# A fused attention, routing and two-layer kernel: expert 0's fixed-weight halves, search visits and waits re-placed, last products ordered by bank

### What is the reference?

```python
# attention: per head a decayed state, y[t] = q[t] @ state
state = f[:, :, t, :, None] * state + np.einsum('bhd,bhe->bhde', k[:, :, t], v[:, :, t])
y[:, :, t] = np.einsum('bhd,bhde->bhe', q[:, :, t], state)
# x: 3072 tokens x 384. Routing: 8 experts, 384 tokens each, taken greedily by logit
logits = x @ w_gate
order = np.argsort(-logits.flatten())     # a token goes to the first expert with room
# expert e on its 384 tokens: w1[e] is 384x1024, w2[e] is 1024x384
out[mask] = np.maximum(x[mask] @ w1[e], 0.0) @ w2[e]
# the fixed layer on all tokens: w_in is 384x2048, w_out is 2048x384
h = out @ w_in
g = np.where(h > 0.0, h, np.exp(np.minimum(h, 0.0)) - 1.0)
return g @ w_out
```

### What does the change do?

It changes expert 0 and the end. GpSimd makes 11 of the 12 blocks of w_in_low during the first search and the twelfth after the gathers; each tile of `h` is then followed by two rows of w_out_low. An indirect DMA with zero indices runs ahead of the first real gather. VectorE makes the first piece of w2_low before the compares of the next search, and `y` waits for w2's pieces one by one. The visits during expert 0 come later in the order, most by one step. While the first rows are gathered, TensorE runs products that nobody reads (16, and 2 between the turns). For the last expert, VectorE takes the last two tiles' subtractions, and the last two `o` steps run bank by bank, so that each bank is copied and stored on its own.

```diff
--- before.py
+++ after.py
@@ -774,6 +774,7 @@
     RING = 4
     LAG = 3
     CATCH_UP = 8
+    HELPED = 2
     PIECES = 3
     FAR = 1e30
     with ExitStack() as ctx:
@@ -864,6 +865,8 @@
         fixed_lower = sem("fixed_lower")
         gathered = [sem(f"gathered{i}") for i in range(TT)]
         rows_asked = sem("rows_asked")
+        rows_tried = sem("rows_tried")
+        ids_zeroed = sem("ids_zeroed")
         pool_turn = sem("pool_turn")
         pe_turn = sem("pe_turn")
         load_turn = sem("load_turn")
@@ -884,10 +887,12 @@
         lo_made = sem("lo_made")
         used = sem("used")
         o_read = sem("o_read")
+        o_done = sem("o_done")
         stored = sem("stored")
 
         OPENED = 7
-        FIXED = 2 * (MI // 4)
+        FIXED = KD * (MI // 4)
+        EARLY_FIXED = FIXED - 1
 
         def order(start, routing, last):
 
@@ -907,8 +912,8 @@
             if last:
                 visits = {("h", 5): 0, ("h", 6): 1, ("y", 4): 2, ("g01", 0): 3}
             elif start:
-                visits = {("h", 1): 0, ("y", 0): 1, ("h", 5): 2, ("y", 2): 3, ("y", 3): 4, ("h", 7): 5, ("y", 5): 6, ("y", 6): 7,
-                          ("g01", 0): 8, ("g", 2): 9, ("o", 0): 10, ("o", 1): 11, ("o", 2): 12, ("o", 4): 13}
+                visits = {("h", 3): 0, ("h", 4): 1, ("y", 2): 2, ("h", 6): 3, ("h", 7): 4, ("y", 4): 5, ("y", 6): 6, ("y", 7): 7,
+                          ("g", 2): 8, ("g", 3): 9, ("o", 1): 10, ("o", 2): 11, ("o", 3): 12, ("o", 5): 13}
             else:
                 visits = {("h", 0): 0, ("h", 1): 1, ("y", 0): 2, ("h", 4): 3, ("h", 5): 4, ("y", 2): 5, ("y", 3): 6, ("h", 7): 7,
                           ("y", 5): 8, ("y", 6): 9, ("g01", 0): 10, ("g", 3): 11, ("o", 0): 12, ("o", 2): 13}
@@ -964,10 +969,11 @@
                                              in_offset=bass.IndirectOffsetOnAxis(ap=ids[slot][:, t:t + 1], axis=0),
                                              bounds_check=tokens - 1).then_inc(gathered[t], 16)
 
-            def store(k, slot):
-                pool.wait_ge(o_read, k * TT + TT)
-                pool.sem_inc(pool_turn, 1)
+            def store(k, slot, apart=False):
                 for t in range(TT):
+                    if apart or t == 0:
+                        pool.wait_ge(o_read, k * TT + (t + 1 if apart else TT))
+                        pool.sem_inc(pool_turn, 1)
                     nc.gpsimd.indirect_dma_start(out=out[:, :], out_offset=bass.IndirectOffsetOnAxis(ap=ids[slot][:, t:t + 1], axis=0),
                                                  in_=o_rows[t][:], in_offset=None,
                                                  bounds_check=tokens - 1).then_inc(stored, 16)
@@ -981,31 +987,29 @@
                 pool.sem_inc(pool_turn, 1)
                 nc.gpsimd.tensor_tensor(t_lo[n % RING][:], whole[n % 3][:], t_hi[n % RING][:], ALU.subtract).then_inc(lo_made, 1)
 
-            def split_fixed(n):
-
-                if n < 2:
-                    half = slice(n * MI * P // 2, (n + 1) * MI * P // 2)
-                    for c in range(half.start, half.stop, 4 * P):
-                        some = slice(c, c + 4 * P)
-                        ins = nc.gpsimd.tensor_tensor(w_in_low[:, KD - 1, some], w_in_raw[:, KD - 1, some], w_in_hi[:, KD - 1, some], ALU.subtract)
-                    ins.then_inc(fixed_lower, 1)
-                else:
-                    rows = slice((n - 2) * MI // 4, (n - 1) * MI // 4)
-                    pool.wait_ge(w_out_upper, n - 1)
-                    for row in range(rows.start, rows.stop):
-                        ins = nc.gpsimd.tensor_tensor(w_out_low[:, row, :], w_out_raw[:, row, :], w_out_hi[:, row, :], ALU.subtract)
-                    ins.then_inc(fixed_lower, 1)
+            def lower_w_in(n):
+
+                piece, c = n // (MI // 4), n % (MI // 4) * 4 * P
+                some = slice(c, c + 4 * P)
+                pool.wait_ge(w_in_upper, piece + 1)
+                nc.gpsimd.tensor_tensor(w_in_low[:, piece, some], w_in_raw[:, piece, some], w_in_hi[:, piece, some], ALU.subtract).then_inc(fixed_lower, 1)
+
+            def lower_w_out(row):
+                pool.wait_ge(w_out_upper, row // 4 + 1)
+                nc.gpsimd.tensor_tensor(w_out_low[:, row, :], w_out_raw[:, row, :], w_out_hi[:, row, :], ALU.subtract).then_inc(fixed_lower, 1)
 
             def expert(k, slot, start, routing, last):
                 gather_at = 9 if start else 3 if last else 7
                 for n in range(MH):
                     lower(k, n)
-                    if start and n < 6:
-                        split_fixed(n)
+                    if start:
+                        lower_w_out(2 * n)
+                        lower_w_out(2 * n + 1)
                     if not start and n == 3:
                         store(k + -1, 1 - slot)
-                for m in range(MI + 1):
-                    if m < MI:
+                own = MI if routing else MI - HELPED
+                for m in range(own + 1):
+                    if m < own:
                         pool.wait_ge(below_ready, k * MI + (m + 1))
                         tile = whole[(MH + m) % 3]
                         pool.sem_inc(pool_turn, 1)
@@ -1017,20 +1021,26 @@
                         if m == gather_at + TT - 1:
                             pool.sem_inc(rows_asked, 1)
 
-            pool.wait_ge(w_in_upper, 2)
-            for piece in range(2):
-                for c in range(0, MI * P, 4 * P):
-                    if c == 0:
-                        pool.wait_ge(hit_ready, 5 + 3 * piece)
-                        pool.sem_inc(pool_turn, 1)
-                    some = slice(c, c + 4 * P)
-                    nc.gpsimd.tensor_tensor(w_in_low[:, piece, some], w_in_raw[:, piece, some], w_in_hi[:, piece, some], ALU.subtract).then_inc(fixed_lower, 1)
-            pool.wait_ge(w_in_upper, 3)
+            nc.gpsimd.memset(ids[0][:], 0).then_inc(ids_zeroed, 1)
+            pool.wait_ge(hit_ready, 4)
+            pool.sem_inc(pool_turn, 1)
+            for n in range(EARLY_FIXED):
+                lower_w_in(n)
             for i in range(3):
                 pool.wait_ge(x_stored[i], tokens // P // 3 * 16 + 1)
+            pool.wait_ge(ids_zeroed, 1)
+            pool.sem_inc(pool_turn, 1)
+            nc.gpsimd.indirect_dma_start(out=x_rows[:, 0, :], out_offset=None, in_=x_dram[:, :],
+                                         in_offset=bass.IndirectOffsetOnAxis(ap=ids[0][:, 0:1], axis=0),
+                                         bounds_check=tokens - 1).then_inc(rows_tried, 16)
+            pool.wait_ge(rows_tried, 16)
             for t in range(TT):
                 gather(0, 0, t)
             pool.sem_inc(rows_asked, 1)
+            pool.wait_ge(w1_split, PIECES)
+            pool.sem_inc(pool_turn, 1)
+            for n in range(EARLY_FIXED, FIXED):
+                lower_w_in(n)
             expert(0, 0, True, True, False)
             with pool.Fori(1, experts - 3, 2) as k:
                 expert(k, 1, False, True, False)
@@ -1038,7 +1048,7 @@
             expert(experts - 3, 1, False, True, False)
             expert(experts - 2, 0, False, True, True)
             expert(experts - 1, 1, False, False, False)
-            store(experts - 1, 1)
+            store(experts - 1, 1, True)
             pool.wait_ge(stored, experts * TT * 16)
 
         @block.scalar
@@ -1065,7 +1075,7 @@
                 act.sem_inc(act_turn, 1)
                 nc.scalar.copy(t_hi[n % RING][:], whole[n % 3][:]).then_inc(g_upper, 1)
 
-            def read_g(k, m):
+            def read_g(k, m, final=False):
                 n = MH + m
                 act.wait_ge(mm_done, k * NT + (n + 1))
                 act.wait_ge(lo_made, k * NT + (n - 2))
@@ -1076,8 +1086,10 @@
                 act.wait_ge(g_read, k * MI + (m + 1))
                 act.sem_inc(act_turn, 1)
                 nc.scalar.activation(below[m % 2][:], below[m % 2][:], ACT.Relu, bias=1.0, scale=-1.0).then_inc(below_ready, 1)
-                if m >= 1:
+                if m >= 1 and not (final and m == MI - 1):
                     upper(k, m - 1)
+                if final and m == MI - 2:
+                    upper(k, m)
                 if m == MI - 1:
                     upper(k, m)
 
@@ -1105,12 +1117,15 @@
                 act.sem_inc(act_turn, 1)
                 nc.scalar.copy(x_hi[:, m, :], bank[:, 0:cap]).then_inc(x_upper, 1)
 
-            def read_rows(k):
-                act.wait_ge(used, k * NT + NT)
+            def read_rows(k, apart=False):
+                if not apart:
+                    act.wait_ge(used, k * NT + NT)
                 if not (isinstance(k, int) and k == 0):
                     act.wait_ge(stored, k * (TT * 16))
                 act.sem_inc(act_turn, 1)
                 for t in range(TT):
+                    if apart:
+                        act.wait_ge(o_done, t + 1)
                     nc.scalar.copy(o_rows[t][:], o_ps[t][:]).then_inc(o_read, 1)
 
```

(65 more changed lines are left out.)

### What did one profiled run look like?

How to read it: one execution, slowest core, us unless ns; L and a number is a source line. 1 busy time by engine, 2 the same in 40 slices (tenths; PEclk the granted TensorE clock), 3 DMA queues, 4 the chain that set the end, 5 groups by cost and what they waited for, 6 DMA issues and landing times.

```text
span 876.6 us, 19221 instructions
## 1 busy us (share of the span) xinstructions
PE 791.3 (90%) x6410; PEld 751.1 (86%) x6410; DVE 499.7 (57%) x993; ACT 466.9 (53%) x983; POOL 530.6 (61%) x500
## 2 busy tenths in 40 slices
PE   1999995258898999999999999999999999999994
PEld 1888884248797989999999999999999999999993
DVE  8999996795575458356734674466457426430000
ACT  4677766041475347535742675267428744753652
POOL 7777881439567438644854585358527763954663
PEclk9999998569999999999999999999999999999998
DMA  6666692130040022003100400040004104000000
GB/s 190 180 195 196 194 328 89 48 124 1 1 154 19 28 77 88 11 28 133 40 5 28 145 28 1 28 145 28 4 26 145 29 27 145 27 1 28 1 1 27
DMA packets 33686, 65.61 MB, mean 75 GB/s; under 512 B 4544, under 2 KB 20928, under 8 KB 33216
## 3 DMA queue, kind: packets, MB, share of 16 engines
q1 hardware_dynamic: 27072, 50.36, 18.0%
q0 software_dynamic: 3072, 9.44, 3.3%
q10 hardware_dynamic: 3456, 4.72, 1.5%
HBM read 55.06 MB, written 9.44 MB: 74 GB/s over the span
## 4 chain that ended last, share of the span: by engine, by line
PE 74%; DVE 8%; POOL 6%; issue 6%; ACT 4%; DMA 1%; ACTq 0%; DVEq 0%; POOLq 0%
PE o_ps L1299 8%; PE o_ps L1300 7%; PE o_ps L1301 7%; PE m_ps L1287 6%; PE m_ps L1288 6%; PE m_ps L1283 6%; PE m_ps L1242 4%; PE o_ps L1257 4%; PE m_ps L1240 3%; PE m_ps L1243 3%; PE o_ps L1259 3%; PE o_ps L1258 3%; PE r_ps L1174 2%; PE y_ps L553 2%; PE a_ps L590 2%
## 5 line engine op out<-in xcount | busy, mean ns | idle before, releaser
L982 POOL TENSOR_TENSOR t_lo<-whole,t_hi 128x384 fp32r<-128x384 f32 x192 | 205.2, 1071 | 100.1 <-ACT t_hi L1059 99.9
L1012 POOL TENSOR_TENSOR whole<-whole,below 128x384 f32<-128x384 f32 x128 | 135.3, 1057 | 159.6 <-ACT below L1078 158.7
L1287 PE MATMUL m_ps<-y_hi,w_in_hi 128*128 128x384 f32 x384 | 133.7, 348 | 4.5 <-ACT y_hi L1088 4.5
L1299 PE MATMUL o_ps<-w_out_hi,t_hi 128*128 128x384 f32 x384 | 132.1, 344 | 5.5 <-POOL t_lo L982 4.7
L1300 PE MATMUL o_ps<-w_out_low,t_hi 128*128 128x384 f32 x384 | 129.8, 338 | 0.0
L1301 PE MATMUL o_ps<-w_out_hi,t_lo 128*128 128x384 f32 x384 | 129.6, 337 | 0.0
L1288 PE MATMUL m_ps<-y_hi,w_in_low 128*128 128x384 f32 x384 | 129.2, 336 | 0.0
L1074 ACT ACTIVATE whole<-m_ps 128x384 f32<-128x384 f32 x128 | 62.8, 490 | 94.9 <-PE m_ps L1283 84.0
L1058 ACT ACTIVATE whole<-m_ps 128x384 f32<-128x384 f32 x64 | 31.5, 492 | 133.9 <-PE m_ps L1240 125.0
L1283 PE MATMUL m_ps<-y_lo,w_in_hi 128*128 128x384 f32 x384 | 86.4, 337 | 0.0
L1299 PEld LDWEIGHTS o_ps<-w_out_hi,t_hi 128*128 128x128 f32 x384 | 72.2, 188 | 9.6 <-issue 9.4
(11 more groups left out here) (202 smaller groups left out, 1689.1 us busy)
## 6 DMA issues: line engine op xcount, KB each, us to landing
w_raw<-w SPq DMA_DIRECT2D x16, 1536.0 KB, 6.8
f_in<-f_t SPq DMA_DIRECT2D x48, 96.0 KB, 2.3
k_in<-k_t SPq DMA_DIRECT2D x48, 96.0 KB, 2.3
q_in<-q_t SPq DMA_DIRECT2D x48, 96.0 KB, 2.3
v_in<-v_rows SPq DMA_DIRECT2D x24, 192.0 KB, 2.6
x_scratch<-x_row ACTq DMA_DIRECT2D x24, 192.0 KB, 1.9
w_in_raw<-w_in SPq DMA_DIRECT2D x1, 3072.0 KB, 12.0
w_out_raw<-w_out SPq DMA_DIRECT2D x1, 3072.0 KB, 21.1
```

The costliest lines, as they stand in the source:

```text
L982: nc.gpsimd.tensor_tensor(t_lo[n % RING][:], whole[n % 3][:], t_hi[n % RING][:], ALU.subtract).then_inc(lo_made, 1)
L1012: nc.gpsimd.tensor_tensor(tile[:], tile[:], below[m % 2][:], ALU.subtract).then_inc(g_made, 1)
L1287: nc.tensor.matmul(bank[:], w_in_hi[:, t, cols], y_hi[:, t, :], start=(t == 0), stop=False)
L1299: nc.tensor.matmul(o_ps[t][:], hi[:, rows], w_out_hi[:, m, :], start=(m == 0), stop=False)
```

### How fast was the old version?

| what | value |
|---|---|
| time, median of 3 runs | 879.88 us (878.89 to 881.36) |
| profiled execution, its own time | 878.33 us |
| its span | 876.6 us |
| TensorE busy | 791.3 us, 90% of the span |
| VectorE, ScalarE, GpSimd busy | 57%, 53%, 61% |
| share of the chain that ended last | TensorE 74%, VectorE 8%, GpSimd 6%, issue 6%, ScalarE 4% |
| GpSimd, first search: 8 blocks of w_in_low, from 152.43 us | 9.83 us |
| TensorE's wait for the first gathered rows, to 183.90 us | 5.08 us |
| TensorE's granted clock, 170 to 190 us | 0.50 |
| VectorE, w2_low for expert 0 in 3 pieces, from 192.55 us | 6.47 us |
| last matmul of expert 0's `y` stage starts | 225.25 us |

### What did the forecast say?

TensorE was taken to bound most of the span, but GpSimd's unbroken queue expert 0's h and y stage. The sum 7.5 - 1 + 3.8 = 10.3 us gave 869.6 us, between 865.5 and 874.0.

### Did it help?

The kernel now needs 1.5% less time.

The changed kernel takes 867.29 us (865.31 to 871.37, 4 runs) against 879.38 us (878.85 to 881.36, 4 runs) of the kernel before. The ratio is 0.9851, with a 95% interval of 0.9823 to 0.9879: 12.1 us less by the medians, whose quotient is 0.9863.

What follows compares the result with a forecast made beforehand.

Steps and rivals of the forecast that it cites:

- The sum for this stage: Expert 0's h and y stage: y was to end near 218 instead of 225.5 us, 7.5 us saved.
- What it gave as reasons beside the queue: Expert 0's h and y stage: y starts on one third of w2; TensorE idles about 6 us, slow clock costs 1.7.
- One loss was forecast that did not come: First search: three more blocks made there may slow VectorE's compares, 1 us lost.
- The unread products: Expert 0: they run in a 5.1 us wait and bring the clock up earlier, within the 7.5 us.
- The end: Last expert: bank by bank copies and stores, about 3.3 us, and shorter VectorE subtractions, perhaps 0.5 us.
- The strongest way to the other side: Expert 0: search and GpSimd contend throughout, TensorE waits 7 us for visits, first search grows 4 us; time 881 us.

### Why was the prediction right?

The forecast was 869.6 us, between 865.5 and 874.0, faster with chance 0.95. Measured were 867.29 us against 879.38 us.

**The main cause** of the gain is that GpSimd's queue between expert 0's tiles became shorter. Four blocks of w_in_low, which took 7.25 us there, went ahead of the stage, and the rows of w_out_low were spread two to a tile, so that two of the 16 come behind the last t_lo. The queue from the first to the last t_lo fell from 31.7 to 25.6 us, and the next stage began 7.6 us earlier, counted from the end of the first search. With only these blocks and rows put back the kernel took 878.29 us, 11.0 us more than the changed one, and the next stage began 1.4 us later than before the change. With GpSimd's part of the change and the new end alone it took 867.23 us, as much as the whole change; the queue was then 24.4 us long. What the blocks and the rows are worth each was not measured. The indirect DMA with zero indices was in both of these kernels. In the second TensorE's first transposition of the gathered rows came 4.31 us after the search instead of 4.84 us, but the first t_lo at 12.83 instead of 12.86 us, so it did not bring the queue forward; no run left it out.

**The sum for this stage** said that expert 0's `y` stage would end 7.5 us earlier. Its last product starts 46.2 us after the search before and 39.3 us after it now, 6.9 us earlier, and the next stage begins 7.6 us earlier. The step was right in that it set GpSimd's work beside TensorE's and expected both to end at nearly the same point. That the size fits so well is in part luck. GpSimd's work was put at 24 us and 3 us of contention, which from an unchanged start makes the queue 4.7 us shorter than 31.7 us. It was 1.4 us shorter still, 25.6 us, and began 1.4 us earlier, at 11.44 instead of 12.86 us after the search: together 7.5 us. TensorE's 144 products of 0.175 us and 3 us of visits, put at about 29 us, add up to 28.2 us.

**What it gave as reasons beside the queue** was mostly wrong. It named the y steps' start on one third of w2, and it counted TensorE's idle time and its slow clock (0.66 for 5 us) as losses to be won back. In the kernel before, they lay under GpSimd's queue, which was busy without a break. With the start on one third of w2, the later visits and the unread products all kept and only the queue undone, the next stage began 1.4 us later than in the kernel before. With these three undone and the short queue kept, the next stage began 6.1 us earlier than before the change, so they are worth 1.5 us of the 7.6 us there, 1.0 us of it by the unread products. At the end even that is not seen: the end came 0.1 us later than in the changed kernel, whose trace loses 1.5 us to a slow clock in expert 0's last steps. Only with the short queue does TensorE's wait cost something: with the visits late and all of w2 waited for, the next stage began 4.5 us later than in the changed kernel.

**One loss was forecast that did not come.** Three more blocks of w_in_low beside the first search were to slow VectorE by 1 us. From the first `reached` of that search to the cast of the token numbers it took 29.47 us before (149.59 to 179.06) and 29.50 us after (153.22 to 182.72). A pair of compares takes 1.02 us with GpSimd idle, in the kernel before,

```profile
163.14 1.02 DVE L1384 TENSOR_TENSOR slot_hot<-best,m_ps 128x384 bf16<-128x384 f32 x2
```

and just as long with GpSimd making its blocks, in the changed kernel:

```profile
157.85 1.02 DVE L1424 TENSOR_TENSOR slot_hot<-best,m_ps 128x384 bf16<-128x384 f32 x2
```

In the `h` stage VectorE is slower beside the same neighbour: a piece of w2_low takes 1.38 us with GpSimd idle for nearly all of it and 1.93 us beside GpSimd, in the changed kernel:

```profile
192.18 1.38 DVE L1416 TENSOR_TENSOR w_low<-w_raw,w_hi 128x1152 fp32r<-128x1152 f32 x1
...
197.64 3.85 DVE L1416 TENSOR_TENSOR w_low<-w_raw,w_hi 128x1152 fp32r<-128x1152 f32 x2
```

The compares of the first search read one operand from PSUM; w2_low reads both from SBUF. The Trainium skill, page "SBUF — State Buffer", section "SBUF: two separate sides", has this as a rule: VectorE and GpSimd lock each other out of a shared pair of ports when the VectorE operation has two SBUF inputs and the GpSimd operation reads SBUF. The trace agrees in both places, 1.02 us unchanged and 1.38 against 1.93 us. No run changed an operand's place to show the cause by itself.

**The unread products** were said to be within the 7.5 us. They bring the first t_lo forward by 1.4 us. Without them the next stage began 1.0 us later, but the kernel took 866.28 us, no more than with them within what was measured. At the end they are worth nothing that can be seen; the trace without them lacks the 1.5 us of slow clock in expert 0's last steps, and whether the products have to do with that is not shown.

**The end** was put at 3.8 us. The last product now starts 9.4 us ahead of the end of the span instead of 12.3 us, and TensorE's gap ahead of the last tiles fell from 0.79 to 0.12 us: 3.6 us together. With the end alone put back both came back in full, 12.3 and 0.79 us, and the kernel took 869.97 us, 2.7 us more by the medians; its trace, too, lacks the 1.5 us of slow clock.

**The terms together**: 7.6 and 3.6 us are 11.2 us, and from the end of the first search to the end of the kernel the traces differ by 11.1 us (697.5 and 686.5). Two smaller differences lie between and nearly cancel: expert 0's `g` stage up to the first transposition of expert 1's rows is 1.3 us shorter, and the slow clock behind that costs 1.5 us. The medians differ by 12.1 us. The forecast of 10.3 us was 1.8 us short of that, of which 1 us is the loss in the search that did not come; the rest is not resolved.

**The strongest way to the other side**, that the search and GpSimd hold each other up until TensorE waits 7 us for visits, did not occur: TensorE's waits for visits in expert 0's `h` and `y` stage sum to under 1 us in the changed kernel.

### What carries over to other kernels?

When one engine's queue is busy without a break through a stage and the others wait for it in turn, the idle time and the slow clock of those others are no second gain as long as that queue is the limit. Take work out of that queue first, and test the rest against the kernel in which that is done, as the others' waits can cost time there. Work that is ready early, as the halves of fixed weights, belongs into a stretch whose limit it does not share. Parts of a change can depend on each other: VectorE made a piece of w2_low ahead of its compares, and TensorE's visits, which need the compares, came later. Each of the two without the other cost 3 us by the traces, and together they cost nothing.

### What was not expected of the hardware?

The attention stage, the same in all these kernels, came out in two lengths that differ by 3.7 us. The difference arises between 20 and 40 us, where fewer instructions are done and the DMA engines move less (146 instead of 179 GB/s), at the same clock, in the kernel before and in the changed one (stretches of the trace):

```profile
20.00:40.00 20.00, 18.28 (x244) 16.29 (x246) 18.83 (x45) 13.41 (x32) 15.00 (x12) 1.00 0.63 179
```

```profile
20.00:40.00 20.00, 18.30 (x195) 16.14 (x197) 15.07 (x38) 10.72 (x25) 12.59 (x10) 1.00 0.50 146
```

Of the eight traces the short form is in five and the long form in three, and which a kernel has in its trace does not follow from what was changed. Its cause was not looked for. It is a third of the gain that was to be measured, so single runs of such kernels are compared by stage.

The granted clock was not the same behind equal waits. In the changed kernel TensorE waited 2.32 us for expert 1's rows and then had 0.67 of its clock in the stretch from 270 to 275 us, which made ten products 0.32 instead of 0.175 us apart, 1.5 us. Without the unread products it waited 2.34 us at the same place and kept 1.00, and so it did after 2.36 us with the blocks and rows put back and after 2.31 us with GpSimd's part and the new end alone. The changed kernel and the one without the unread products:

```profile
270.00:275.00 5.00, 5.00 (x23) 4.96 (x22) 1.81 (x3) 2.27 (x5) 2.12 (x3) 0.67 0.00 0
```

```profile
270.00:275.00 5.00, 5.00 (x31) 4.96 (x31) 2.39 (x2) 2.82 (x8) 3.50 (x4) 1.00 0.00 0
```

The Trainium skill, page "TensorE: Matmul & The Clock Gate", section "Part 1: The HAM clock gate", says that the same kernel can run a different number of matmuls at the low clock from one run to the next. No run here shows that: these traces are of different kernels, and the difference between them can't be put down to chance alone.
